# Attention head of a Strassen MLP kernel: q loaded in whole rows, the root split between ScalarE and VectorE, fewer fillers and new engine orders

### Which function is being tuned?

```python
# q, k, v: (8, 8, 576, 64) f32
kv = np.einsum('bhsd,bhse->bhde', k, v)
out = np.einsum('bhsd,bhde->bhse', q, kv)
rms = np.sqrt(np.mean(out * out, axis=-1, keepdims=True) + 1e-06)
x = (out / rms * g_norm).transpose(0, 2, 1, 3).reshape(4608, 512)
# first MLP: d_model 512, d_ff 1536
x = (1 / (1 + np.exp(-(x @ w_gate))) * (x @ w_val)) @ w_out
# second MLP: the same shapes, the gate is g * sigmoid(g)
g = x @ w2_gate
out = (g * (1 / (1 + np.exp(-g))) * (x @ w2_val)) @ w2_out
```

### What was edited?

q is loaded with both heads of a unit in one transfer of whole rows, where before each head was a transfer of its own that wrote rows of 64 numbers side by side; the transposes of q now take two chunks of one head at a time, and kv is copied out of PSUM four times per unit, so that each head's kv stands on both halves of the partitions.
For units 0 to 7 the root is a Sqrt on ScalarE (`unit_root`) and a reciprocal on VectorE, no longer a power on GpSimd.
Units 8 to 11 get input places of their own. The fillers go from 23 to 8. All engines have new orders in the head and in stages 0 and 1 (the stage orders of ScalarE and VectorE are cut below, as are some waits).

```diff
--- before.py
+++ after.py
...
     v_src = v.rearrange("b h (p c) d -> p (b h) (c d)", c=CH)
-    q_src = q.rearrange("b h (p c) d -> (b h) p c d", c=CH)
...
         k_early = [att(SP_, 2 * CH * D) for _ in range(SETS)]
         v_early = [att(SP_, 2 * CH * D) for _ in range(SETS)]
-        q_early = [att(SP_, 2 * CH * D) for _ in range(2)][::-1]
-        kv_early = [att_o[:, i * D:(i + 1) * D] for i in range(2)]
...
+        BETWEEN = EARLY - 2
+        between = [xraw[0:SP_, t, 2 * i:2 * i + 2, :].rearrange("p a n -> p (a n)") for t in range(2) for i in range(2)]
+        k_at = {SHARED: k_early[0], SHARED + 1: k_early[2], BETWEEN: between[0], BETWEEN + 1: between[2]}
+        v_at = {SHARED: v_early[0], SHARED + 1: v_early[1], BETWEEN: between[1], BETWEEN + 1: between[3]}
+        q_at = {SHARED: q_early[0], BETWEEN: q_early[2], BETWEEN + 1: q_early[2]}
...
-        kv_late = att_late(P, D)
+        kv_late = att_late(P, 2 * D)
...
-        def q_in(u):
-            q = q_between if u == BETWEEN else q_early[u % 2] if u < EARLY else q_late
-            return q.rearrange("p (c e) -> p c e", c=CH)
+        def q_in(u, h=None):
+            if u == SHARED + 1:
+                return (c21_buf[0:SP_], att_o[0:SP_, CH * D:2 * CH * D])[h]
+            q = q_at[u] if u in q_at else q_early[u % SETS] if u < EARLY else q_late
+            q = q.rearrange("p (h x) -> p h x", h=2)
+            return q if h is None else q[:, h]
...
-            return kv_early[u % 2] if u < EARLY else kv_late
+            return (kv_early[u % 2] if u < EARLY else kv_late).rearrange("p (h d) -> p h d", h=2)
...
-        q_loaded = [sem(f"q_loaded{i}") for i in range(2)]
+        q_loaded = [sem(f"q_loaded{i}") for i in range(SETS)]
...
+        def n_q(u):
+            pieces = u // SETS + 1 + (u >= SHARED + 1 and u % SETS == (SHARED + 1) % SETS)
+            return 16 * pieces
...
-        FILLERS = {0: 4, 1: 4, 2: 4, 3: 2, 4: 1, 5: 1, 7: 1}
+        FILLERS = {0: 4, 1: 2, 2: 2}
         FILL = 256
-        filler = xs.rearrange("p a n -> p (a n)")[:, 0:FILL]
+        filler = att_o[:, 4 * D:4 * D + FILL]
...
-        KVQ_FIRST = ({5: 9, 15: 10}, {11: 11})
-        O_FIRST = ({7: 9}, {1: 10, 15: 11})
-        XT_FIRST = ({1: 7, 15: 8}, {9: 9, 22: 10})
+        KVQ_FIRST = ({17: 9}, {4: 10, 20: 11}, {3: 12, 17: 13})
+        O_FIRST = ({4: 8, 20: 9}, {7: 10, 23: 11}, {6: 12, 20: 13})
+        XT_FIRST = ({1: 7}, {2: 8, 18: 9}, {1: 10, 14: 11, 27: 12})
...
-                elif u == BETWEEN:
+                elif u >= BETWEEN:
                     sp.wait_ge(x_lo, n_x(0, X_ORDER[-1]))
+                elif u >= SHARED:
+                    sp.wait_ge(kv_made, u - 1)
                 elif u >= SETS:
                     sp.wait_ge(kv_made, u - SETS + 1)
                 for dst, src in ((k_in(u), k_src), (v_in(u), v_src)):
                     sp.dma_start(dst, src[:, 2 * u:2 * u + 2, :]).then_inc(kv_loaded[u % SETS], 16)
                 if u > EARLY:
                     sp.wait_ge(qT_made, u)
-                elif 2 <= u < BETWEEN:
-                    sp.wait_ge(qT_made, u - 1)
-                for h in range(2):
-                    sp.dma_start(q_in(u)[:, :, h * D:(h + 1) * D], q_src[2 * u + h]).then_inc(q_loaded[u % 2], 16)
+                elif u == BETWEEN + 1:
+                    sp.wait_ge(qT_made, BETWEEN + 1)
+                elif u == SHARED:
+                    sp.wait_ge(qT_made, SHARED - 1)
+                elif SETS <= u < SHARED:
+                    sp.wait_ge(qT_made, u - SETS + 1)
+                if u == SHARED + 1:
+                    for h in range(2):
+                        sp.dma_start(q_in(u, h), q_src[:, 2 * u + h, :]).then_inc(q_loaded[u % SETS], 16)
+                else:
+                    sp.dma_start(q_in(u), q_src[:, 2 * u:2 * u + 2, :]).then_inc(q_loaded[u % SETS], 16)
             def store_xT(u):
                 b, pr = u // UPB, u % UPB
...
                         sp.dma_start(dst, src).then_inc(out_stored[t], 16)
             load_unit(0)
+            load_w(0)
             load_unit(1)
+            load_unit(2)
+            load_unit(3)
             for d in (0, D):
                 sp.dma_start(g2[d:d + D, :], g_norm.rearrange("(d a) -> d a", a=1)).then_inc(g_loaded, 16)
-            load_w(0)
-            load_unit(2)
-            load_unit(3)
+            load_w(1)
             load_unit(4)
-            load_w(1)
             load_unit(5)
             load_unit(6)
             load_unit(7)
+            load_w(2)
             load_unit(8)
-            load_w(2)
+            store_xT(5)
+            store_xT(4)
             load_unit(9)
-            store_xT(4)
             load_w(3)
-            store_xT(5)
-            load_unit(10)
-            store_xo(0, 1)
-            store_xT(6)
             store_xT(7)
...
-                pe.wait_ge(q_loaded[u % 2], 32 * (u // 2 + 1))
-                for c in range(CH):
-                    mm = pe.transpose(ps[:, b + c // HALF, c % HALF * SP_:(c % HALF + 1) * SP_], q_in(u)[:, c, :],
-                                      ident[0:SP_, 0:SP_])
+                pe.wait_ge(q_loaded[u % SETS], n_q(u))
+                for h in range(2):
+                    for k in range(HALF):
+                        mm = pe.transpose(ps[:, b + h, k * SP_:(k + 1) * SP_], q_in(u, h)[:, 2 * k * D:2 * (k + 1) * D],
+                                          ident[0:SP_, 0:SP_])
                 mm.then_inc(qT_made, 1)
...
-                for c in range(CH):
+                for k in range(HALF):
                     for h in range(2):
-                        hd = slice(h * D, (h + 1) * D)
-                        mm = pe.matmul(ps[0:SP_, att_bank(u) + h, c * D:(c + 1) * D], qT(u)[hd, c * SP_:(c + 1) * SP_],
-                                       kv_sb(u)[hd, :], start=True, stop=True)
+                        at, chunk = (2 * k + h) * D, (HALF * h + k) * SP_
+                        for r in range(2):
+                            rd = slice(r * D, (r + 1) * D)
+                            mm = pe.matmul(ps[0:SP_, att_bank(u) + r, at:at + D], qT(u)[rd, chunk:chunk + SP_],
+                                           kv_sb(u)[rd, h, :], start=True, stop=True)
                 mm.then_inc(o_made, 1)
...
             unit_kv_qT(0)
             unit_kv_qT(1)
             unit_o(0)
+            unit_kv_qT(2)
             unit_o(1)
-            unit_kv_qT(2)
+            unit_o(2)
             unit_xT(0)
-            unit_o(2)
             unit_kv_qT(3)
-            unit_kv_qT(4)
             unit_xT(1)
             unit_o(3)
+            unit_kv_qT(4)
             unit_xT(2)
             unit_o(4)
+            unit_xT(3)
             unit_kv_qT(5)
-            pe.wait_ge(xT_ready, 3)
-            for _ in range(2):
-                keep_warm(att_bank(6))
+            unit_kv_qT(6)
             unit_o(5)
-            unit_xT(3)
-            unit_kv_qT(6)
             unit_xT(4)
+            unit_o(6)
             unit_kv_qT(7)
-            unit_o(6)
-            pe.wait_ge(xT_ready, 5)
-            for _ in range(2):
-                keep_warm(att_bank(8))
+            unit_xT(5)
             unit_o(7)
-            unit_xT(5)
             unit_kv_qT(8)
-            pe.wait_ge(xT_ready, 6)
-            for _ in range(2):
-                keep_warm(att_bank(5))
-            unit_o(8)
             unit_xT(6)
...
-                    act.wait_ge(xT_ready, 8 if pr == 4 else 4)
+                    act.wait_ge(xT_ready, {1: 2, 2: 4, 4: 8}[pr])
...
-                nc.scalar.activation(kv_sb(u), ps[:, b + 1, HALF * SP_:HALF * SP_ + D], ACT.Copy).then_inc(kv_copied, 1)
+                for h in range(2):
+                    for r in range(2):
+                        mv = nc.scalar.activation(kv_sb(u)[r * D:(r + 1) * D, h], ps[h * D:(h + 1) * D, b + 1, HALF * SP_:HALF * SP_ + D], ACT.Copy)
+                mv.then_inc(kv_copied, 1)
...
+            def unit_root(u):
+                act.wait_ge(summed_sq, u + 1)
+                if u >= 2:
+                    act.wait_ge(rrms_ready, u - 1)
+                nc.scalar.activation(msq[:, u % 2], ssum[:, u % 2], ACT.Sqrt, bias=eps[:], scale=1.0 / D).then_inc(msq_ready, 1)
             def unit_xT(u):
                 b = att_bank(u)
                 pr = u % UPB
...
-            act.wait_ge(mhalf_ready, 1)
-            nc.scalar.activation(ssum[:, 0, 0:1], mhalf[:, 0:1], ACT.Sigmoid)
-            act.wait_ge(g_loaded, 32)
+            act.wait_ge(eps_ready, 1)
+            nc.scalar.activation(ssum[:, 0, 0:1], eps[:], ACT.Sqrt)
             unit_kv_qT(0)
+            split_w(0, RAW)
+            split_w(0, SUMMED)
+            unit_sq(0)
             unit_kv_qT(1)
-            unit_sq(0)
+            unit_root(0)
+            unit_kv_qT(2)
             unit_sq(1)
-            split_w(0, RAW)
-            unit_kv_qT(2)
+            unit_sq(2)
+            unit_root(1)
             unit_xT(0)
-            unit_sq(2)
```

(268 more changed lines are left out.)

1 line of the change is left out of this document (added).

### What does the profiler show before the change?

The page is one execution under the profiler, slowest core; times in us unless marked ns, Lnnn a source line. Parts: engine busy times, 40 slices in busy tenths (PEclk is TensorE's granted clock), DMA queues, the critical chain, the costliest instruction groups (busy, mean ns, idle before and its releaser), DMA issues.

```text
span 1732.0 us, 32020 instructions
## 1 busy us (share of the span) xinstructions
PE 1710.3 (99%) x11794; PEld 1681.0 (97%) x11794; DVE 1190.9 (69%) x1934; ACT 872.7 (50%) x1675; POOL 381.3 (22%) x326
## 2 busy tenths in 40 slices
PE   8899999999999999999999999999999999999998
PEld 7899999999999999999999999999999999999998
DVE  4876677787666678666679877787755557755555
ACT  5666666555444445444456555555443445444443
POOL 5722222013111125111135000013111134211111
PEclk9999999999999999999999999999999999999999
DMA  9787887586555566555565555566555565755652
GB/s 238 250 264 209 274 253 216 215 291 238 200 201 199 193 218 254 194 194 204 198 203 205 187 199 201 201 227 219 215 197 201 201 226 204 243 195 186 199 194 70
DMA packets 217115, 367.00 MB, mean 212 GB/s; under 512 B 50048, under 2 KB 181632, under 8 KB 216960
## 3 DMA queue, kind: packets, MB, share of 16 engines
q1 hardware_dynamic: 216528, 364.56, 63.2%
q10 hardware_dynamic: 432, 0.39, 0.1%
HBM read 234.36 MB, written 130.55 MB: 211 GB/s over the span
## 4 chain that ended last, share of the span: by engine, by line
PE 90%; issue 3%; DVE 2%; DMA 2%; POOL 1%; SPq 1%; ACT 1%; POOLq 0%; DVEq 0%; ACTq 0%
PE ps L829 70%; PE ps L817 15%; PE ps L708 2%; PE ps L693 1%; DMA wops<-in_v_dram 1%; PE ps L698 1%; PE ps L720 1%; POOL rrms L1580 1%; DVE arena L1370 0%; DVE xo L1231 0%; DVE wa L1226 0%; SPq L520 0%; DMA wops<-in_moe_w_out_dram 0%; SPq L417 0%; DMA arena<-x 0%
## 5 line engine op out<-in xcount | busy, mean ns | idle before, releaser
L829 PE MATMUL ps<-xo,wa 128*128 128x384 f32 x6048 | 1068.6, 335 | 3.2 <-DVE arena L1370 2.0
L829 PEld LDWEIGHTS ps<-xo,wa 128*128 128x128 f32 x6048 | 1046.0, 188 | 6.9 <-DVE arena L1370 3.4
L1022 ACT ACTIVATE arena<-ps 128x384 f32<-128x384 f32 (+2 forms) x648 | 316.8, 490 | 593.7 <-PE ps L829 525.0
L1370 DVE TENSOR_TENSOR arena<-ps,arena 128x384 f32<-128x384 f32 (+2 forms) x648 | 351.1, 553 | 362.4 <-PE ps L829 262.6
L1644 POOL TENSOR_TENSOR arena<-arena 128x384 f32<-128x384 f32 (+2 forms) x144 | 153.4, 1090 | 715.2 <-DVE arena L1370 715.2
L1320 DVE TENSOR_TENSOR hop<-arena,hop 128x384 fp32r<-128x384 f32 (+1 forms) x396 | 266.8, 696 | 36.8 <-ACT hop L1004 32.4
L817 PE MATMUL ps<-wb,hop 128*128 128x256 f32 x2268 | 275.6, 283 | 0.8 <-issue 0.7
L817 PEld LDWEIGHTS ps<-wb,hop 128*128 128x128 f32 x2268 | 274.4, 192 | 1.4 <-issue 1.4
L829 PE MATMUL ps<-hop,wb 128*128 128x384 f32 x1512 | 272.2, 336 | 0.2
L829 PEld LDWEIGHTS ps<-hop,wb 128*128 128x128 f32 x1512 | 260.9, 188 | 2.9 <-issue 1.0
L1004 ACT ACTIVATE hop<-arena 128x384 fp32r<-128x384 f32 (+1 forms) x396 | 233.3, 608 | 57.7 <-DVE arena L1388 35.4
(11 more groups left out here) (69 smaller groups left out, 800.7 us busy)
## 6 DMA issues: line engine op xcount, KB each, us to landing
xo<-x_operands SPq DMA_DIRECT2D x168, 768.0 KB, 6.1
x_operands<-xo SPq DMA_DIRECT2D x84, 768.0 KB, 5.3
x<-arena SPq DMA_DIRECT2D x120, 384.0 KB, 3.0
arena<-x SPq DMA_DIRECT2D x96, 384.0 KB, 4.5
xraw<-x SPq DMA_DIRECT2D x22, 768.0 KB, 6.3
wops<-in_moe_w_gate_dram SPq DMA_DIRECT2D x24, 256.0 KB, 5.0
wops<-in_moe_w_val_dram SPq DMA_DIRECT2D x24, 256.0 KB, 4.4
wops<-in_moe_w_out_dram SPq DMA_DIRECT2D x48, 128.0 KB, 2.2
```

The lines of the kernel that those rows point to most:

```text
L829: mm = pe.matmul(dst, lhsT, rhs, start=(pr in (1, 5, 2) and c == 0 and i == 0), stop=(c == 1 and i == 2), skip_group_check=(pr in (6, 7, 4 ...
L1022: nc.scalar.activation(dst, bank_part(X_BANK, qq, w, side), ACT.Copy).then_inc(copied, 1)
L1370: nc.vector.tensor_tensor(dst, acc, buf, ALU.add).then_inc(summed, 1)
```

### How fast was the old version?

| | |
|---|---|
| time, median of 3 runs (range) | 1732.79 us (1732.22 to 1732.85) |
| the profiled execution's own span | 1732.0 us |
| TensorE matmul busy in that span | 1710.3 us (99%) |
| VectorE, ScalarE, GpSimd busy | 1190.9, 872.7, 381.3 us |
| granted TensorE clock, mean | 0.999 |

### Faster or slower?

The kernel now needs 0.68% more time.

| | before | after |
|---|---|---|
| time, median (range) | 1732.82 us (1732.22 to 1735.02, 4 runs) | 1744.58 us (1741.02 to 1747.70, 4 runs) |
| ratio, 95% interval | | 1.0068 [1.0055, 1.0080] |
| the profiled execution's own span | 1732.0 us | 1741.0 us |
| mean granted TensorE clock in it | 0.999 | 0.989 |
| first matmul of stage 0 in it | 46.23 us | 56.17 us |

The change made the kernel about 0.7% slower. In the profiled executions all of it lies ahead of stage 0: from the first matmul of stage 0 to the end of the span there are 1732.0 - 46.23 = 1685.8 us before and 1741.0 - 56.17 = 1684.8 us after. So the head is 9.9 us longer and the rest 1 us shorter.

The account below looks back on a forecast made before the run. TensorE's work was taken to bound the kernel (1710.3 of 1732.0 us busy). Fillers saved 9.1 us, head gaps cost 2 to 3, stages 0 and 1 gained about 1: about 7.5 us gained, 1725.3 us, range 1717 to 1734.

Parts of the forecast that it names:

- 15 fillers fewer as 9.1 us gained: Head: cutting the fillers from 23 to 8 saves 15 x 0.61 = 9.1 us of TensorE time.
- the rival: Head and later units: without fillers the clock falls, and ScalarE's longer chain delays unit_o; near 1738 us, slower 0.14.
- Stage 0 should begin at 39 to 41 us: End of the head: units come sooner, so stage 0's first matmul, at 46.23 us before, moves to 39 to 41.
- Gaps in the head 2 to 3 us more: Head, ahead of stage 0: TensorE's gaps grow by 2 to 3 us, as no fillers fill them now.
- ScalarE's three more copies of kv per unit as a counterweight: ScalarE: 0.67 us more per unit, about 6 us over nine units before stage 0; 13 us at worst in later units.
- Gaps in stages 0 and 1 about 1 us less: Stages 0 and 1: TensorE's gaps shrink by about 1 us, counted as gain.
- The remaining 11.6 us of gaps: After the first 200 us, which hold 10.4 us of gaps: TensorE's other 11.6 us come later and stay.

### Why was the prediction wrong?

The prediction was a gain of 7.5 us, 1725.3 us, in a range from 1717 to 1734; measured were 1744.58 us, 1.0068 [1.0055, 1.0080] of before.

- **The main cause.** Cutting the fillers (matmuls whose output nobody reads) from 23 to 8 let TensorE's granted clock fall to 0.50, the lower of its two levels, from 28.2 to 58.9 us of the profiled execution; by the matmuls' durations it was at that level from 5 to 18 us too. The same matmuls of a unit then took 1.55 us in place of 0.92, the attention matmuls ahead of stage 0 took 44.4 us in place of 30.4, and stage 0 began at 56.17 us in place of 46.23. The kernel before with nothing but its fillers cut to 8 took 1744.70 us (1.0056 [1.0039, 1.0073]), and the changed kernel with 12 full fillers and 20 of half width in TensorE's waits took 1735.18 us (1.0008 [0.9999, 1.0018]). In line with that, the unchanged kernel's one slow execution in 19 (1742.29 us) is also the one with the lowest recorded mean clock, 0.992; the other 18 took 1731.34 to 1735.76 us at 0.997 to 0.999.
- **The step that failed: 15 fillers fewer as 9.1 us gained.** The prediction counted fillers as a pure cost at 0.61 us each. They took 6.2 us less (14.0 to 7.8), since each of the 8 left took 0.97 us at the lower clock, and the lower clock cost 14.0 us on the attention matmuls. It named the fall of the clock only as the rival, at 1738 us together with ScalarE's longer chain; the fall of the clock came true, and its size was too small there, since the clock stayed low for 30 us.
- **"Stage 0 should begin at 39 to 41 us", because the transfers are the limit and q in whole rows relieves them.** That failed. In the first 30 us the packets under 512 B went from 7,901 to 546, and the rate only from 234 to 239 GB/s. The packets did take less of the 16 DMA engines' time (by the profile's count, which can pass 100%: 102.9% for 7.14 MB, 109.7% for 7.00 MB before), but a high share with small packets did not mean that larger packets bring more bytes; what set the rate, no run shows. The new order of loads also puts the first weights ahead of the second unit, and TensorE then waited 1.46 us for that unit's v, which it did not before. The Trainium skill, "DMA: Bandwidth & Descriptors", section "Specifications", states 512 B as the least size for line rate; this trace shows hardly any gain in the rate, 234 against 239 GB/s, and the measurement decides here. The two profiles in question:

```profile
DMA packets 12612, 7.03 MB, mean 234 GB/s; under 512 B 7901, under 2 KB 12610, under 8 KB 12610
```

```profile
DMA packets 6559, 7.16 MB, mean 239 GB/s; under 512 B 546, under 2 KB 6558, under 8 KB 6558
```

- **Gaps in the head 2 to 3 us more.** A little under that: TensorE's idle time ahead of stage 0 went from 46.2 - 41.4 = 4.8 to 56.1 - 49.7 = 6.4 us, 1.6 more.
- **ScalarE's three more copies of kv per unit as a counterweight, up to 13 us in the twenty later units.** Right in the head, not later. With the clock held by 34 fillers TensorE waited 5.7 us in the first 62 us for the copy of q that stands behind these copies, and 1.7 us with q's old layout and one copy per unit. In the changed kernel the waits that its trace lists for the twenty later units come to 0.5 us in all.
- **Gaps in stages 0 and 1 about 1 us less.** The way was right, and the gaps fell by more: in the 200 us from stage 0's first matmul TensorE's idle time went from 200.00 - 194.43 = 5.6 to 200.00 - 196.59 = 3.4 us. What follows that matmul took only 1.0 us less (1684.8 in place of 1685.8), as it now holds one more unit's product (1.24 us) and begins at the lower clock. The windows, before and after:

```profile
46.23:246.23 200.00, 194.43 (x1818) 180.69 (x1816) 152.72 (x231) 130.40 (x238) 72.76 (x35) 1.00 0.79 242
```

```profile
56.17:256.17 200.00, 196.59 (x1842) 183.39 (x1840) 150.40 (x231) 142.46 (x295) 61.22 (x30) 0.99 0.76 246
```

- **"The remaining 11.6 us of gaps".** 1732.0 - 1710.3 is 21.7 us of gaps in all, and 21.7 - 10.4 is 11.3; nothing in the sum hangs on it.
- **The rest of the change** (whole rows, the root off GpSimd, the orders) brought nothing that can be measured even with the clock mostly restored: 1.0008 [0.9999, 1.0018]. The new layout of q may even cost time: with 34 fillers the changed kernel took 1.0049 [1.0033, 1.0066] of the time before, and 1.0016 [1.0004, 1.0029] with q's old layout put back; how much of that difference is the clock's is open.

### What carries over to other kernels?

Work that nobody reads can hold TensorE's clock, as the fillers did here: before removing it, ask what the other matmuls will run at, and price its absence by the same matmul's duration at both levels (0.92 and 1.55 us here), not by its own busy time. Put such fillers into waits that exist anyway, right before the instruction that waits: about the same filler work gave 1.0039 ahead of the loads (23 full fillers) and 1.0008 mostly in the waits (12 full, 20 of half width), and 34 full ones ahead of the loads gave 1.0049. And when TensorE's busy share rises while its clock is at the lower level, read the durations, not the share.

### What was not expected of the hardware?

- The clock stayed at 0.50 from 28.2 us although TensorE was busy 9.83 of 10 us from 40 to 50 us; it was back at 58.9 us, 2.7 us after the first matmul of stage 0.
- With the clock off its upper level in the head, the executions of one kernel spread more: 1741.02 to 1747.70 us after the change, 1740.55 to 1747.55 with the old orders and 8 fillers, but 1732.22 to 1735.02 us before. In a longer series the kernel before had one execution of 19 at 1742.29 us, with a recorded mean clock of 0.992. It has no trace; a fall of the clock with all 23 fillers in place would fit, and is not shown. Each kernel has one trace, so where the clock fell in the other executions is not known. One execution of the changed kernel took 1747.70 us at a recorded mean clock of 0.999; it has no trace, and why is open.
